# Convolution and two-matrix MLP: the first half tile reordered, with TensorE forming the low parts of the first matrix

### Which function is being tuned?

```python
# x [4, 4096, 192], weight_gen [4, 4096, 8, 7]: softmax-weighted causal window of 7 rows, per head
w = np.exp(weight_gen - max); w = w / (sum(w) + 1e-09)
x_unf = x_pad[:, idx, :].reshape(B, S, K, H, group)
x = np.einsum('bshk,bskhg->bshg', w, x_unf).reshape(16384, 192)
# w_in [192, 2048], w_out [2048, 192]
h = x @ w_in
g = h * (1.0 / (1.0 + np.exp(-h)))
out = g @ w_out
```

### What was edited?

The low parts of the first matrix are no longer made by ScalarE and an accumulating DMA. TensorE multiplies an identity with the raw matrix (fp32) and minus identity with the rounded one into the same bank, and ScalarE copies each of eight such banks into the low part. The loads of x, of the window weights and of the matrices are split and put on other queues; the hidden chunks are taken in another order, in which a piece of the matrix is contiguous. The convolutions of the first two tiles use five wide operations for each half tile in place of 13 (of a half or a whole tile). In unit 0, six chunk pairs are computed together, one slot after another, in banks that are first cleared by a product with zeros; the two further pairs and the second matrix follow. The zero products before it are 12 in place of 26 and no longer wait for the convolution. The second matrix is handled in halves, still with an accumulating DMA. TensorE's loop over the 14 middle pairs of tiles (seven pairs a turn) is written out in full.

```diff
...
-    CONV_AT_0 = [2, 2, 1, 1, 2, 2, 1, 1, 1, 0, 0, 0, 0, 0, 0, 0]
-    TURN_0, SPLIT_0 = 9, 10
-    NEXT_AT_0 = [0] * 12 + [1, 1, 1, 0]
-    CONV_AT_1 = [1] * 10 + [0] * 6
-    TURN_1, SPLIT_1 = 10, 11
+    WIDE = 5
...
+    FIRST_CONV_AFTER = {1: (1,), 3: (2,), 7: (3, 4)}
+    FIRST_TURN, FIRST_ROUND, FIRST_SPLIT = 8, 13, 13
+    NEXT_WIDE = 3
+    WIDE_AT_1 = [0, 1, 1, 1, 1, 1, 1, 1] + [0] * 8
+    TURN_1, SPLIT_1 = 8, 10
...
-    ROUND_IN_AT_0 = {0: 2, 3: 3}
-    ROUND_OUT_AT_0 = {1: 1, 4: 2, 6: 3}
-    SPLIT_OUT_AT_0 = {3: 1, 6: 2, 9: 3}
-    WARM_AFTER, WARM_PRODUCTS = 6, 26
+    LOADS = [(0, 1), (1, 2), (2, 4)]
+    LOAD_OF = [0, 1, 2, 2]
+    OUT_HALVES = 2
+    ROUND_OUT_AFTER, SPLIT_OUT_AFTER = 5, 7
+    TOGETHER = 6
+    WARM_PRODUCTS = 12
+    LOW_COLS = IN_PIECE // 2
...
-        def load_w_in(queue, n):
-            def chunks_of(rows, parity):
-                return rows.rearrange("k (c two f) -> k c two f", two=2, f=P)[:, n * (PIECE // 2):(n + 1) * (PIECE // 2), parity, :]
-            cols = slice(n * IN_PIECE, (n + 1) * IN_PIECE)
-            for r in range(2):
-                for slot, rows in enumerate((w_in_main[ROW_HALVES[r], :], w_in_main[ROW_HALVES[1 - r], :], w_in_rem_rows)):
-                    queue.dma_start(w_in_raw[ROW_HALVES[r], slot, cols].rearrange("k (c f) -> k c f", f=P),
-                                    chunks_of(rows, r)).then_inc(w_in_loaded[n], 16)
+        def load_halo(queue, lane, loaded):
+            queue.dma_start(x_win[0][lane::BATCH_L, 0:HALO], x_lanes[lane - 1::BATCH_L, RUN_D - HALO:]).then_inc(loaded, 16)
+        def load_w_in(queue, n, r):
+            a, b = LOADS[n]
+            cols = slice(a * IN_PIECE, b * IN_PIECE)
+            of = slice(r * (F // 2) + cols.start, r * (F // 2) + cols.stop)
+            for slot, rows in enumerate((w_in_main[ROW_HALVES[r], of], w_in_main[ROW_HALVES[1 - r], of], w_in_rem_rows[:, of])):
+                queue.dma_start(w_in_raw[ROW_HALVES[r], slot, cols], rows).then_inc(w_in_loaded[n][r], 16)
...
+        def swap_half(queue, x, r, moved):
+            queue.dma_start(x[ROW_HALVES[r], X_SWAPPED, LEFT].bitcast(F32), x[ROW_HALVES[1 - r], X_MAIN, LEFT].bitcast(F32)
+                            ).then_inc(moved, 16)
...
+        def initial_bank(j):
+            p, r = j // 2, j % 2
+            bank = out_a[r] if p in (4, 5) else h_bank[p % TOGETHER // 2 * 2 + r]
+            return bank[:, COL_HALVES[p % 2]]
+        def initial_place(j):
+            return j % G_RING, COL_HALVES[j // G_RING]
...
-            load_gen(0)
+            sp.dma_start(gen[:, 0:FIRST_ITEMS.stop * K], gen_lanes[:, 0:FIRST_ITEMS.stop * K]).then_inc(gen_first_loaded, 16)
             sp.wait_ge(halo_zeroed, 1)
-            for lane in range(1, BATCH_L):
-                sp.dma_start(x_win[0][lane::BATCH_L, 0:HALO], x_lanes[lane - 1::BATCH_L, RUN_D - HALO:]
-                             ).then_inc(x_loaded[0], 16)
-            load_w_in(sp, 1)
+            for lane in HALO_BY_SP:
+                load_halo(sp, lane, x_loaded[0])
+            load_w_in(sp, 1, 0)
+            load_w_in(sp, 2, 0)
+            sp.dma_start(x_win[0][:, HALO + TD // 2:], x_lanes[:, TD // 2:TD]).then_inc(x_right_loaded, 16)
+            sp.wait_ge(first_high_ready, 1)
+            for r in range(2):
+                swap_half(sp, x_high[0], r, first_high_swapped)
+            sp.wait_ge(first_high_ready, 2)
+            for r in range(2):
+                move_rem(sp, x_high[0], r, first_high_rem_moved)
...
-            load_w_in(sp, 2)
-            load_w_in(sp, 3)
-            sp.wait_ge(x_low_ready, 1)
-            move_x(sp, x_low[0], LEFT, x_low_moved[0])
...
-            def split_in(n):
-                cols = slice(n * IN_PIECE, (n + 1) * IN_PIECE)
-                pool.wait_ge(w_in_rounded, 2 * n + 2)
-                pool.dma_start(w_in_low[:, :, cols].bitcast(F32), w_in_raw[:, :, cols], accum_op=ALU.add
-                               ).then_inc(w_in_split[n], 16)
...
-            for n in range(PIECES):
+            pool.wait_ge(halo_zeroed, 1)
+            for lane in HALO_BY_POOL:
+                load_halo(pool, lane, halo_by_pool)
+            load_w_in(pool, 0, 1)
+            nc.gpsimd.memset(identity[:, :], 0.0).then_inc(identity_set, 1)
+            pool.wait_ge(identity_set, 1)
+            nc.gpsimd.affine_select(identity[:, :], identity[:, :], pattern=[[-1, P]], compare_op=ALU.not_equal, fill=1.0,
+                                    base=0, channel_multiplier=1).then_inc(identity_set, 1)
+            for n in range(1, len(LOADS)):
+                load_w_in(pool, n, 1)
+            for n in range(OUT_HALVES):
                 load_w_out(n)
-            split_in(0)
-            split_out(0)
-            split_in(1)
-            split_in(2)
-            split_out(1)
-            split_in(3)
-            split_out(2)
-            split_out(3)
+            pool.wait_ge(first_low_ready, 1)
+            for r in range(2):
+                swap_half(pool, x_low[0], r, first_low_swapped)
+            pool.wait_ge(first_low_ready, 2)
+            for r in range(2):
+                move_rem(pool, x_low[0], r, first_low_rem_moved)
+            for n in range(OUT_HALVES):
+                split_out(n)
...
+            def low_part(k):
+                bank = (*h_bank, *out_a, *out_b)[k][:, 0:SLOTS * LOW_COLS].rearrange("p (s c) -> p s c", s=SLOTS)
+                cols = slice(k * LOW_COLS, (k + 1) * LOW_COLS)
+                for r in range(2):
+                    pe.wait_ge(w_in_loaded[LOAD_OF[k // 2]][r], 16 * SLOTS)
+                nc.tensor.matmul(bank, identity[:, :], w_in_raw[:, :, cols], start=True, stop=False)
+                pe.wait_ge(w_in_rounded, k // 2 + 1)
+                nc.tensor.matmul(bank, minus_identity[:, :], w_in_high[:, :, cols], start=False, stop=True
+                                 ).then_inc(w_in_lows_ready, 1)
+            def first_slot(p, slot, low_x, low_w):
+                cols = slice(p * P, (p + 1) * P)
+                x, w = x_low[0] if low_x else x_high[0], w_in_low if low_w else w_in_high
+                last = slot == SLOTS - 1 and low_x
+                for r, rows in enumerate(ROW_HALVES):
+                    done = nc.tensor.matmul(initial_bank(2 * p + r), w[rows, slot, cols], x[rows, X_SLOTS[slot], LEFT],
+                                            start=False, stop=last and p % 2 == 1)
+                    if last:
+                        done.then_inc(h_ready, 1)
+            def clear_banks(banks):
+                for r, rows in enumerate(ROW_HALVES):
+                    nc.tensor.matmul(banks[r][:, :], warm[rows, 0:P], warm[rows, :], start=True, stop=False)
             def unit_0():
-                for p in range(CHUNK_PAIRS):
-                    if p % 2 == 0:
-                        pe.wait_ge(w_in_split[p // 2], 16)
-                    first_pair(0, p, 0, LEFT, X_MOVES, wait_hidden=p >= 2)
-                    for k in ((0, 1) if p == 3 else (p - 2,) if p > 3 else ()):
-                        if k % 2 == 0:
-                            pe.wait_ge(w_out_split[k // 2], 16)
-                            pe.wait_ge(w_out_rem_split, k // 2 + 1)
-                        second_pair(0, 0, k, LEFT, last_part=False)
+                together = range(TOGETHER)
+                for pairs in (range(0, 4), range(4, TOGETHER)):
+                    if pairs.start == 0:
+                        pe.wait_ge(first_high_ready, 1)
+                    else:
+                        pe.wait_ge(w_in_split, TOGETHER)
+                        clear_banks(out_a)
+                    for p in pairs:
+                        first_slot(p, 0, False, False)
+                        first_slot(p, 0, False, True)
+                    if pairs.start == 0:
+                        pe.wait_ge(first_low_ready, 1)
+                    for p in pairs:
+                        first_slot(p, 0, True, False)
+                pe.wait_ge(first_high_swapped, 16 * 2)
+                for p in together:
+                    first_slot(p, 1, False, False)
+                    first_slot(p, 1, False, True)
+                pe.wait_ge(first_low_swapped, 16 * 2)
+                for p in together:
+                    first_slot(p, 1, True, False)
+                pe.wait_ge(first_high_rem_moved, 16 * 2)
+                for p in together:
+                    first_slot(p, 2, False, False)
+                    first_slot(p, 2, False, True)
+                    if p == 0:
+                        pe.wait_ge(first_low_rem_moved, 16 * 2)
+                    first_slot(p, 2, True, False)
+                pe.wait_ge(w_in_split, 2 * PIECES)
+                pe.wait_ge(g_high_ready, 4)
+                clear_banks(h_bank[0:2])
+                for p in range(TOGETHER, CHUNK_PAIRS):
+                    for low_x, low_w in ((False, False), (False, True), (True, False)):
+                        for slot in range(SLOTS):
```

(206 more changed lines are left out.)

141 lines of the change are left out of this document (78 added, 63 removed).

### What does the profiler show before the change?

One profiled execution on the slowest core, in us unless ns is written; L12 is line 12 of the kernel. 1 busy time (PEld: TensorE's weight loads), 2 busy tenths in 40 slices (PEclk: granted clock), 3 DMA queues, 4 the chain that ended last, 5 costly groups with the idle time before them and its releaser, 6 DMA issues.

```text
span 1153.2 us, 25354 instructions
## 1 busy us (share of the span) xinstructions
PE 1121.6 (97%) x10058; PEld 1034.6 (90%) x10058; DVE 906.0 (79%) x1326; ACT 658.3 (57%) x1225; POOL 13.3 (1%) x20
## 2 busy tenths in 40 slices
PE   4889999999999999999999999999999999999997
PEld 3879999999999999999988888888888888888886
DVE  4788978878797787888778787787888788788752
ACT  3664656466565664656556565664656565565553
POOL 2100000000000000000000000000000000000000
PEclk9899999999999999999999999999999999999999
DMA  8522221212221212221212221212221212221110
GB/s 209 102 56 78 71 78 39 73 44 64 78 70 52 60 51 64 70 78 50 62 45 64 78 70 51 60 51 64 70 78 49 63 50 57 78 70 35 31 51 14
DMA packets 39098, 74.29 MB, mean 64 GB/s; under 512 B 6256, under 2 KB 14048, under 8 KB 39008
## 3 DMA queue, kind: packets, MB, share of 16 engines
q1 hardware_dynamic: 34992, 67.64, 20.2%
q0 software_dynamic: 2688, 4.20, 1.9%
q10 hardware_dynamic: 1328, 1.05, 0.3%
HBM read 24.10 MB, written 12.58 MB: 32 GB/s over the span
## 4 chain that ended last, share of the span: by engine, by line
PE 94%; DVE 2%; DMA 1%; SPq 1%; ACT 1%; issue 0%; ACTq 0%
PE h_bank L355 15%; PE h_bank L345 15%; PE h_bank L347 15%; PE out_a L372 10%; PE out_a L376 10%; PE out_a L374 10%; PE out_b L385 10%; PE out_b L383 10%; DVE conv L601 1%; DMA x_win<-in_x_lanes 1%; DVE term L596 0%; SPq L226 0%; DMA x_low<-x_low 0%; SPq L228 0%; DVE g_low L623 0%; SPq L254 0%
## 5 line engine op out<-in xcount | busy, mean ns | idle before, releaser
L455 ACT ACTIVATE g_full<-h_bank 128x512 f32<-128x512 f32 (+1 forms) x528 | 311.7, 590 | 436.6 <-PE h_bank L355 436.5
L623 DVE TENSOR_TENSOR g_low<-g_full,g_high 128x512 fp32r<-128x512 f32 (+1 forms) x528 | 353.2, 669 | 220.0 <-ACT g_high L456 219.0
L345 PE MATMUL h_bank<-x_high,w_in_high 64*128 64x512 f32 (+1 forms) x1584 | 326.1, 383 | 7.9 <-DMA x_high<-x_high 4.6
L347 PE MATMUL h_bank<-x_high,w_in_low 64*128 64x512 f32 (+1 forms) x1584 | 325.0, 381 | 0.0
L456 ACT ACTIVATE g_high<-h_bank 128x512 fp32r<-128x512 f32 (+1 forms) x528 | 313.6, 594 | 0.0
L355 PE MATMUL h_bank<-x_low,w_in_high 64*128 64x512 f32 (+1 forms) x1584 | 226.5, 382 | 2.9 <-DMA x_low<-x_low 2.9
L372 PE MATMUL out_a<-g_high,w_out_high 64*128 64x512 f32 (+1 forms) x1056 | 217.1, 381 | 0.0
L385 PE MATMUL out_b<-g_low,w_out_rem 64*128 64x512 f32 (+1 forms) x1056 | 217.0, 380 | 0.0
L374 PE MATMUL out_a<-g_high,w_out_low 64*128 64x512 f32 (+1 forms) x1056 | 217.0, 380 | 0.0
L383 PE MATMUL out_b<-g_high,w_out_rem 64*128 64x512 f32 (+1 forms) x1056 | 217.0, 380 | 0.0
L376 PE MATMUL out_a<-g_low,w_out_high 64*128 64x512 f32 (+1 forms) x1056 | 216.9, 380 | 0.0
(11 more groups left out here) (47 smaller groups left out, 405.4 us busy)
## 6 DMA issues: line engine op xcount, KB each, us to landing
x_win<-in_x_lanes SPq DMA_DIRECT2D x31, 528.0 KB, 3.6
x_high<-x_high SPq DMA_DIRECT2D x124, 128.0 KB, 2.7
x_low<-x_low SPq DMA_DIRECT2D x124, 128.0 KB, 3.1
out_lanes<-rows_out SPq DMA_DIRECT2D x32, 384.0 KB, 2.3
gen<-in_gen_lanes SPq DMA_DIRECT2D x16, 224.0 KB, 3.7
w_in_low<-w_in_raw POOLq DMA_DIRECT2D x4, 384.0 KB, 5.0
w_out_raw<-in_w_out_main POOLq DMA_DIRECT2D x4, 256.0 KB, 5.7
w_out_low<-w_out_raw POOLq DMA_DIRECT2D x4, 256.0 KB, 5.2
```

Of the source, the lines that this page charges most:

```text
L345: nc.tensor.matmul(h[r], w_in_high[rows, slot, cols], xh[rows, x_slot, n], start=slot == 0, stop=False)
L347: nc.tensor.matmul(h[r], w_in_low[rows, slot, cols], xh[rows, x_slot, n], start=False, stop=False)
L455: nc.scalar.activation(g_full[:, c % G_RING, n], h, ACT.Silu)
L623: nc.vector.tensor_tensor(g_low[:, s, n], g_full[:, s, n], g_high[:, s, n].bitcast(F32), ALU.subtract).then_inc(g_low_ready, 1)
```

### How fast was the old version?

| | us |
|---|---|
| median of 3 runs (lowest, highest) | 1156.37 (1156.03, 1157.48) |
| the profiled execution | 1155.09 |
| span of its profile | 1153.2 |
| busy: TensorE matmul | 1121.6 (97%) |
| busy: VectorE | 906.0 (79%) |
| busy: ScalarE | 658.3 (57%) |
| busy: GpSimd | 13.3 (1%) |

### What was expected?

TensorE works almost without a gap from 75 us, so only the opening chain could shrink. Gains of 6 us (unit 1's x), 3.0 (waits) and 1.1 (loop) sum to 10, less 1.5, giving 1148.0 us; range 1141.0 to 1154.5.

### Did it help?

Run time went down by 1.1%.

| | before | after |
|---|---|---|
| median, us | 1156.20 (1154.08 to 1157.48) | 1143.75 (1143.47 to 1144.12) |
| profiled execution, us | 1155.09 | 1143.88 |
| span of its profile, us | 1153.2 | 1142.1 |
| TensorE matmul, busy us | 1121.6 | 1122.8 |

The ratio is 0.9894, 95% interval 0.9877 to 0.9911: 12.45 us less by the medians. TensorE is as long busy as before (1122.8 and 1121.6 us); what went is time in which it stood idle at the start.

A forecast was written before the change was run, and what follows sets the result against it.

The forecast's parts named there:

- The first Silu 3 us earlier, near 24 us: Opening: with halves of x loaded on more queues, the first Silu comes near 24 us instead of 27.07, 3 us earlier.
- the first real product: Opening, TensorE: after the first matrix's rounding, eight bank copies and the identity products, it comes near 18 us.
- The convolution: Opening: the first convolution starts 3 us earlier, near 8.5 to 9 us instead of 11.77.
- Unit 1's x near 41 us, 6 us gained: End of unit 0: unit 1 has its hidden values and x near 41 us, against 47 before, 6 us gained.
- 32 activations at 0.38 us each: Unit 0: ScalarE sets the pace, its activations taking 12.2 us, with about 3 us of rounding between them.
- The two waits of the first whole tile saved, 3.0 us: TensorE's waits of 1.83 and 1.15 us for moved x vanish, as that x comes while unit 1 runs.
- VectorE's wide operations: Next tile's preparation: they shorten VectorE's work so its x comes during unit 1, saving two waits, 3.0 us.
- 1.5 us taken off for new stalls in unit 1: Unit 1: deduction from the gain, because VectorE has splits and wide operations in one queue.
- The loop's gap of 1.1 us: TensorE's loop over middle tile pairs: written out, it loses its one gap of 1.1 us.
- The named danger: Opening: low parts delay the first Silu to 33 us, lower clock through unit 0, no wait saved: 1159 us.

### Why was the prediction right?

The kernel took 1143.75 us after against 1156.20 us before (ratio 0.9894, interval 0.9877 to 0.9911); forecast were 1148.0 us and a range of 1141.0 to 1154.5 us. The direction was right, and the place for most of it, the first 75 us. Of the terms of its sum two held, the first Silu and the loop; the stage behind the first Silu was mis-sized, two waits that were to go stayed, and a deduction was not needed. That the sum came within 4.3 us is in part luck, as these errors were of both signs.

**The main cause.** The opening is shorter, mainly because the preparation of the first matrix is over when the first x arrives, instead of standing between the Silus of unit 0, the first half tile. In the profiles the new kernel is 11.1 us faster: 3.0 us by the first Silu (24.11 instead of 27.07 us), 4.1 us from there to the rounding of the next x (10.49 instead of 14.57), 0.5 us in moving this x to TensorE, 2.2 us in unit 1, the second half tile, and 1.35 us in all that follows. TensorE is as long busy as before.

Before, ScalarE did 6.99 us of matrix work between the Silus of unit 0, after 2.42 us. The queue of ScalarE sets the length of that stage but for its end, where it waits for VectorE's transposition (2.02 us before, 0.25 after). With 2.6 us of copies that nothing uses added to it in the new kernel the stage grew by 2.58 us (13.07 instead of 10.49), and with 2.8 us of matrix work moved ahead of it in the old kernel it shrank by 2.2 us (12.36 instead of 14.57). The times show less: 1144.42 us against 1143.75, which their intervals do not tell apart, and 1154.14 against 1155.46 us.

What makes it possible to have the matrix ready so early is TensorE: with the low parts made again by ScalarE's negative and an accumulating DMA, and all else new, the kernel took 1149.79 us, 6.0 us more. These DMAs take 8.0 to 10.4 us there, TensorE waits 7.69 us for them, the moves of the low x behind them on the same queue land after 9.1 to 10.3 us instead of 2.1 to 4.5, and the first Silu comes at 30.68 us instead of 24.11. The 6.0 us are what the low parts by DMA cost in the new order, not a share of the 12.45 us: with the same kind of DMA the old order had its first Silu at 27.07 us. The Trainium skill, page "DMA: Bandwidth & Descriptors", section "SWDGE vs HWDGE vs iDMA", says that a transfer that accumulates can only be issued from GpSimd; the traces agree in that all these transfers stand on GpSimd's queue.

**The first Silu 3 us earlier, near 24 us: right, by another way.** It came at 24.11 us (27.07 before), and the first real product at 18.07 us, forecast 18. The convolution started at 7.01 us, not 8.5 to 9, but nothing came of that: x was transposed by 13.81 us and ScalarE took it at 16.00 us, behind the rounding of the matrix, for whose last loads it had waited until 13.78 us. Two errors made up for each other here, which is luck. With x loaded the old way the kernel took 1147.59 us, 3.8 us more, mostly because the matrix arrived late: ScalarE got its last pieces at 18.14 us, while the convolution was only 1.8 us later. The opening of this kernel hangs on the landing of the matrix more than on that of x.

**Unit 1's x near 41 us, 6 us gained: mis-sized, with two errors that hide each other.** TensorE used the moved high x of unit 1 at 40.40 us without a wait, where before it waited until 47.04 us, and had the moved low x at 42.07 us, before at 49.62 us: at least 6.6 us and 7.5 us. The forecast took 32 activations at 0.38 us each, 12.2 us. In the timeline they start 0.26 to 0.27 us apart (24.11, 24.39, 24.66 us), so 32 of them are about 8.5 us; the duration in a row holds a part that overlaps with the next instruction. On the other side its terms, 24 + 12.2 + 3, make 39.2 us, and 1.8 us to the 41 had no source. The way from ScalarE's rounding of this x, at 34.60 us, to TensorE was much longer: eight moves leave SyncE's queue one after the other from 35.25 to 40.6 us, and the last lands at 42.07 us. The Trainium skill, page "ScalarE: Activation LUTs", section "What ACT_TABLE_LOAD costs", gives 186 ns + 0.833 ns for each element of a row for an activation with immediate scale and bias, with about 93 ns of overlap back to back. By that page it would be 0.40 us each and 0.31 us apart for 256 elements, an estimate; the trace has 0.38 and 0.27 us, and the measurement decides.

**The two waits of the first whole tile saved, 3.0 us: wrong.** They stayed, 2.21 and 1.28 us against 1.83 and 1.15. VectorE did begin to transpose the tile's x 10.5 us earlier, at 53.93 instead of 64.45 us, but TensorE was done with unit 1 10.3 us earlier too, at 60.18 instead of 70.45 us. In both kernels the transposition began about 6 us ahead of that. What comes late is the moves of x: they leave SyncE's queue from 56.35 to 62.81 us (66.87 to 72.65 before), and TensorE has the last of them 9.8 us after ScalarE began to round x (9.1 before).

**What unit 1 gave instead.** Unit 1 became 2.2 us shorter (23.0 instead of 25.2 us) for a reason that the prediction does not name, and that part of the sum is luck. In the kernel before, TensorE stood idle 0.84 and 1.71 us for the moved x of unit 1 and then ran at a granted clock of 0.50 from 51.1 to 54.5 us, which is 1.7 us lost; after, it waited once, 0.91 us, and the clock stayed at 1.00 until it had done unit 1's work. A wait of 0.96 us for a rounded hidden value is gone as well, and the two waits of the tile are 0.5 us longer. Together this makes nearly all of the 2.2 us. So VectorE's wide operations need not be called on for it: they kept the tile's x in step with TensorE, but what they are worth was not tried alone.

**1.5 us taken off for new stalls in unit 1: not needed.** From 42.07 us to the end of unit 1 TensorE has no idle row.

**The loop's gap of 1.1 us: right.** From the second wait of the first whole tile to the end it is 1077.0 us after and 1078.35 us before; with the loop put back the gap of 1.1 us and a stage of 1078.4 us came back, though its 1143.60 us could not be told from 1143.75.

The named danger, a first Silu at 33 us and the lower clock through unit 0 for 1159 us, did not come about. With the low parts by DMA part of it did, a first Silu at 30.68 us, and it cost 6.0 us.

Computing six chunk pairs together, slot by slot, had little or no part in the gain: pair by pair the kernel took 1144.53 us, which their intervals do not tell from 1143.75. What stays open is the share of the wide convolutions and of the second matrix's new place in unit 0. The losses of 6.0 and 3.8 us don't add up to shares, since both act on the first Silu. Nor do the profiles show all of the 12.45 us between the medians: the two profiled executions are 11.2 us apart.

### What carries over to other kernels?

At the start of a kernel, ask which engine's queue stands between the first result and the steady state, and take from it all that could be done while the first loads are still landing; an idle engine may take such work over even in a form that is slow by itself (fp32 products with an identity here), if it takes a transfer of 5 to 10 us, and the queue behind it, out of the chain. When pricing a row of many short instructions, take the distance between their starts from the timeline, not the duration of one. A wait that ends last can keep its length while all ahead of it shrinks: forecast where it ends, and look for what makes it: here it was the queue of moves behind the engine that was made faster.

### What did the hardware show?

The same accumulating DMA of 384 KB took 4.6 to 5.9 us in the kernel before, where the four were issued at 14.63, 18.99, 29.48 and 33.93 us, the first two (5.1 and 5.9 us) while pieces of the matrix were still being loaded. It took 8.0 to 10.4 us with the low parts by DMA in the new kernel, where the four were issued from 11.61 to 17.21 us, close upon each other and right behind four loads of the second matrix on the same queue. Which of these makes the difference is not shown. Four moves of 64 KB behind them on that queue took 9.1 to 10.3 us to land, without them 2.1 to 4.5 us.

A pair of fp32 products of 384 columns with the identity and the fp32r one behind it repeat every 0.82 us (10.50, 11.32, 12.14 us), so that all eight low parts need under 7 us.

TensorE's granted clock fell from 1.00 to 0.50 (2.4 to 1.2 GHz) for some microseconds after idle stretches in all kernels: from 20 to 25 us after 7.69 us of idleness with the low parts by DMA, from 34 to 37 us after the pauses of unit 0 in the kernel after, and from 51.1 to 54.5 us after 0.84 and 1.71 us of idleness in the kernel before. Not every pause was followed by it: the kernel after kept 1.00 behind its wait of 0.91 us at 42.07 us. In the kernel before, the 2.55 us of waiting cost another 1.7 us behind them.
